# A static job schedule of a fused attention and mixture-of-experts kernel: order of the first batch, deadlines for turned keys, units a step, places after the last step

### Which function is being tuned?

```python
# attention: batch 4, heads 8, seq 576, head_dim 64
scores = scale * np.matmul(q, k.transpose(0, 1, 3, 2))
kth = np.partition(scores, -32, axis=-1)[..., -32:-31]
scores = np.where(scores >= kth, scores, -1e9)
attn = softmax(scores)                       # denominator + 1e-9
x = (attn @ v) as [B, S, 512]
# mixer, d_ff 1024
x_prev = x shifted by one token
xk = mu_k * x + (1 - mu_k) * x_prev          # xr the same with mu_r
k = np.maximum(xk @ w_k, 0.0)
x = sigmoid(xr @ w_r) * (k * k @ w_v)
# experts: 8, logits from w_gate; a local gate lets a token keep the expert of the token before it
out[b, s] = p[e] * (np.maximum(x[b, s] @ w1[e], 0.0) @ w2[e])
```

### What was edited?

In the first batch the short chunk is attended second, and that batch's tokens are cut into five blocks where they were four. Keys and queries of a later batch may be turned from one batch ahead on, two slots after the pair that held their buffer was turned; a deadline six steps ahead of their batch puts them first, and until then other jobs go first. Up to four mixing units a slot are laid out, where it was two. The denominators are made on ScalarE, where GpSimd made them. Behind the last step the places A and B hold 1.7 and 2.6 us of jobs; they had no bound there. In the last block the logits come ahead of the rows.

```diff
--- before.py
+++ after.py
@@ -31,7 +31,7 @@
 
 
 CPB = FULL + 1
-ORDER = [[0, 1, 2, 3, 4] for _ in range(B - 1)] + [[4, 0, 1, 2, 3]]
+ORDER = [[0, 4, 1, 2, 3]] + [[0, 1, 2, 3, 4] for _ in range(B - 2)] + [[4, 0, 1, 2, 3]]
 STEPS = [(b, c, p) for b in range(B) for c in ORDER[b] for p in range(PAIRS if c < FULL else PAIRS // 2)]
 NSTEPS = len(STEPS)
 SPB = NSTEPS // B
@@ -51,7 +51,9 @@
 
 BLOCKS = []
 for _b in range(B):
-    if _b < B - 1:
+    if _b == 0:
+        _cuts = [(0, 128, 0), (513, 576, 4), (128, 256, 1), (256, 384, 2), (384, 513, 3)]
+    elif _b < B - 1:
         _cuts = [(0, 128, 0), (128, 256, 1), (256, 384, 2), (384, 576, 4)]
     else:
         _cuts = [(513, 576, 4), (0, 128, 0), (128, 256, 1), (256, 384, 2), (384, 513, 3)]
@@ -101,6 +103,8 @@
 ROOM = {"A": 2.9, "B": 2.9}
 BUSY = {"A": 2.3, "B": 2.0}
 ENDS = {"A": 3, "B": 3}
+
+TAIL = {"A": 1.7, "B": 2.6}
 KQ_FIRST = [(kind, g, 0) for g in range(2) for kind in "KQT"]
 
 
@@ -111,24 +115,23 @@
     finished, drained, mixed, squared, scaled = {}, {}, {}, {}, {}
     todo = []
     for g in range(2, B * PAIRS):
-        ready = g - 2 if g < PAIRS else (g // PAIRS - 1) * SPB + 3 * (g % PAIRS) + 4
-        todo += [(kind, g, 0, ready) for kind in "KQT"]
+        todo += [(kind, g, 0, max(0, (g // PAIRS - 1) * SPB)) for kind in "KQT"]
     for q in range(B * CPB):
         todo.append(("X", q, 0, chunk_end(q) + 3))
     for i, (b, t0, n, q) in enumerate(BLOCKS):
         for kind, total in (("k", FC), ("r", DC), ("v", DC)):
             todo += [(kind, i, x, 0) for x in range(packed(i, total)[1])]
-        for f in range(CH):
-            if f in logits_of(i):
-                todo.append(("g", b * CH + f, i, 0))
-        if logits_of(i):
-            todo.append(("l", i, 0, 0))
+        rows = [("g", b * CH + f, i, 0) for f in logits_of(i)]
+        logits = [("l", i, 0, 0)] if rows else []
+        todo += rows + logits if i < NBLK - 1 else logits + rows
     rank = {"K": 0, "Q": 0, "T": 0, "X": 1, "l": 2, "g": 2, "v": 2, "r": 2, "k": 2}
     todo.sort(key=lambda j: (rank[j[0]],))
 
     def available(job, k, place):
 
         kind, at, x, ready = job
+        if kind in "KQT" and (k, place) < (loaded_at.get(at, NSTEPS), ""):
+            return False
         if k < ready or kind == "X" and k == ready and place != "B":
             return False
         if kind == "X":
@@ -143,16 +146,22 @@
             return all(scaled.get((i, y), k) < k for y in range(packed(i, DC)[1]))
         return True
 
+    def needed(g):
+
+        return g // PAIRS * SPB + g % PAIRS * (1 if ORDER[g // PAIRS][0] < FULL else 0) - 6 - (2 if g < PAIRS else 0)
+
+    loaded_at = {g: 0 for g in range(4)}
     started = None
     k, room = 0, 0.0
     while todo or started:
         for place in "AB":
             done = 0
-            room = min(room, 0.0) + ROOM[place]
-            ends = ENDS[place] if k <= NSTEPS else 99
-            while ends > 0 and (room > 0 or k > NSTEPS) and (started or todo):
+            room = min(room, 0.0) + (ROOM if k < NSTEPS else TAIL)[place]
+            ends = ENDS[place]
+            while ends > 0 and room > 0 and (started or todo):
                 if started is None:
-                    job = next((j for j in todo if available(j, k, place)), None)
+                    can = [j for j in todo if available(j, k, place)]
+                    job = next((j for j in can if j[0] not in "KQT" or k >= needed(j[1])), next(iter(can), None))
                     if job is None:
                         break
                     todo.remove(job)
@@ -167,6 +176,8 @@
                     started = None
                     ends -= 1
                     finished[job[:3]] = (k, place)
+                    if job[0] == "T":
+                        loaded_at[job[1] + 2] = k + 2
                     where = (k, ("A1", "A2", "A3")[min(done, 2)]) if place == "A" else (k, "B") if done == 0 else (k + 1, "C")
                     done += 1
                     evict.setdefault(where, []).append(len(order) - 1)
@@ -176,7 +187,7 @@
                         squared[job[1], job[2]] = at
                     if job[0] == "v":
                         scaled[job[1], job[2]] = at
-        free = 2 if k <= NSTEPS else DC
+        free = DC
         for i, (b, t0, n, q) in enumerate(BLOCKS):
             for c in range(DC):
                 if free and (i, c) not in mixed and drained.get(("X", q, 0), k + 1) <= k and all(
@@ -515,14 +526,6 @@
                     wait(pool, relu_done, 2 * n + t + 1)
                     nc.gpsimd.tensor_tensor(P[n % 2][:, t, :], SC[n % 3][:, t, :], P[n % 2][:, t, :], ALU.subtract).then_inc(sub_done, 1)
 
-            def denominators(n):
-
-                i = SEEN[n]
-                cols = columns(n)
-                wait(pool, o_ready, n + 1)
-                wait(pool, rc_done, i - 1)
-                nc.gpsimd.tensor_scalar(DEN[:, i % 2, 0:cols], OS[:, i % 2, 0:cols, D], 1e-9, None, ALU.add).then_inc(den_done, 1)
-
             def normalize(n):
 
                 i = SEEN[n]
@@ -601,8 +604,6 @@
                     add_mix(*u)
                     if n + 2 < len(MIX_AT[k]):
                         difference(*MIX_AT[k][n + 2])
-                if k - 2 in SEEN:
-                    denominators(k - 2)
                 products(k, "B")
 
 
@@ -674,6 +675,14 @@
                 wait(act, pv_done, n + 1)
                 wait(act, norm_done, i - 1)
                 nc.scalar.activation(OS[:, i % 2, 2 * p:2 * p + 2, :], PO, ACT.Copy).then_inc(o_ready, 1)
+
+            def denominators(n):
+
+                i = SEEN[n]
+                cols = columns(n)
+                wait(act, o_ready, n + 1)
+                wait(act, rc_done, i - 1)
+                nc.scalar.activation(DEN[:, i % 2, 0:cols], OS[:, i % 2, 0:cols, D], ACT.Copy, bias=1e-9).then_inc(den_done, 1)
 
             def mix_terms(i, c):
 
@@ -759,6 +768,8 @@
                     outputs_out(k - 2)
                 for u in MIX_AT.get(k, []):
                     mix_terms(*u)
+                if k - 2 in SEEN:
+                    denominators(k - 2)
                 job_evicts(k, "B")
```

### Where does the old version spend its time?

The page is one execution under the profiler, slowest core; times in us unless marked ns, Lnnn a source line. Parts: engine busy times, 40 slices in busy tenths (PEclk is TensorE's granted clock), DMA queues, the critical chain, the costliest instruction groups (busy, mean ns, idle before and its releaser), DMA issues.

```text
span 1185.5 us, 25480 instructions
## 1 busy us (share of the span) xinstructions
PE 1096.7 (93%) x9916; PEld 935.7 (79%) x9917; DVE 798.2 (67%) x1649; ACT 539.8 (46%) x899; POOL 441.6 (37%) x561
## 2 busy tenths in 40 slices
PE   5999999899999999999999999974799999999996
PEld 3888898888888888888898899973677777777774
DVE  6999999999999989999999997004322121221211
ACT  3656766766766666766675666220011111111110
POOL 1235555455544545545464455330211121111111
PEclk8999999999999999999999899985799999999998
DMA  6810010200110200000000000008432723421110
GB/s 139 257 27 17 22 28 8 60 16 22 35 28 9 54 22 22 14 9 2 14 8 2 15 2 9 8 14 327 156 123 85 251 94 141 160 87 35 34 35 4
DMA packets 81748, 71.00 MB, mean 60 GB/s; under 512 B 61992, under 2 KB 61992, under 8 KB 81643
## 3 DMA queue, kind: packets, MB, share of 16 engines
q1 hardware_dynamic: 77586, 58.26, 15.8%
q0 software_dynamic: 4000, 11.28, 2.9%
q10 hardware_dynamic: 56, 0.02, 0.0%
HBM read 60.08 MB, written 11.27 MB: 60 GB/s over the span
## 4 chain that ended last, share of the span: by engine, by line
PE 83%; ACT 5%; SPq 4%; issue 4%; POOL 1%; DMA 1%; DVE 1%; ACTq 0%; POOLq 0%; DVEq 0%
PE PM L1105 17%; PE SIX L1223 14%; PE PM L1102 11%; PE PM L1230 10%; PE SIX L1057 8%; PE SIX L1043 6%; PE SIX L1028 5%; PE PM L1135 5%; PE SIX L1230 2%; SPq L433 1%; PE PM L1120 1%; SPq L421 1%; ACT BIG L667 1%; SPq L432 1%; ACT P L650 1%
## 5 line engine op out<-in xcount | busy, mean ns | idle before, releaser
L838 DVE MAX8 TOP<-BIG 128x8 f32<-128x576 f32 x576 | 406.4, 745 | 17.4 <-ACT BIG L661 17.1
L847 DVE MATCH_REPLACE8 BIG<-TOP,BIG 128x576 f32<-128x576 f32 x432 | 316.9, 740 | 0.0
L516 POOL TENSOR_TENSOR P<-BIG,P 128x576 f32<-128x576 f32 x144 | 202.9, 1430 | 79.3 <-ACT P L650 78.9
L1105 PE MATMUL PM<-XM,WMIX 128*128 128x128 f32 (+3 forms) x1632 | 215.9, 288 | 7.9 <-POOL XM L551 4.2
L1105 PEld LDWEIGHTS PM<-XM,WMIX 128*128 128x128 f32 x1632 | 203.1, 193 | 11.4 <-issue 4.3
L977 DVE TENSOR_SCALAR WMIX<-SIX 128x512 f32<-128x512 f32 x22 | 15.2, 692 | 238.7 <-PE SIX L1223 238.7
L1102 PE MATMUL PM<-KSQ,WMIX 128*128 128x128 f32 (+3 forms) x1088 | 141.9, 286 | 0.1
L1102 PEld LDWEIGHTS PM<-KSQ,WMIX 128*128 128x128 f32 x1088 | 134.2, 191 | 1.4 <-ACT XROW L727 0.2
L1230 PE MATMUL PM<-BIG,WMIX 128*128 x288 | 126.6, 592 | 0.0
L661 ACT ACTIVATE BIG<-SIX 128x1152 f32<-128x1152 f32 x72 | 81.5, 1132 | 85.9 <-PE SIX L1028 77.6
L650 ACT ACTIVATE P<-BIG,NB 128x576 f32<-128x576 f32 x144 | 103.1, 766 | 5.9 <-DVE NB L824 5.9
(11 more groups left out here) (128 smaller groups left out, 1205.0 us busy)
## 6 DMA issues: line engine op xcount, KB each, us to landing
BIG<-in_moe_w SPq DMA_DIRECT2D x16, 2048.0 KB, 13.3
x_rows<-XROW SPq DMA_DIRECT2D x24, 192.0 KB, 2.0
BIG<-in_k SPq DMA_DIRECT2D x32, 128.0 KB, 2.5
BIG<-in_q SPq DMA_DIRECT2D x32, 128.0 KB, 2.5
BIG<-in_v SPq DMA_DIRECT2D x32, 128.0 KB, 2.4
WMIX<-in_moe_w_k SPq DMA_DIRECT2D x1, 2048.0 KB, 8.8
WMIX<-in_moe_w_v SPq DMA_DIRECT2D x1, 2048.0 KB, 14.1
WMIX<-in_moe_w_r SPq DMA_DIRECT2D x1, 1024.0 KB, 10.7
```

The lines of the kernel that those rows point to most:

```text
L516: nc.gpsimd.tensor_tensor(P[n % 2][:, t, :], SC[n % 3][:, t, :], P[n % 2][:, t, :], ALU.subtract).then_inc(sub_done, 1)
L838: nc.vector.max(TOP[:, n % 2, t, 8 * r:8 * r + 8], src[:, t, :]).then_inc(top, 1)
L847: nc.vector.match_replace(WK[:, t, :], TOP[:, n % 2, t, 8 * r:8 * r + 8], src[:, t, :], NEG).then_inc(top, 1)
L1105: last = nc.tensor.matmul(o, (wk if kind == "k" else wr)[:, c, f * 128:(f + 1) * 128], XM[:, at % 2, "kr".index(kind), c, 0:n], start=(c = ...
```

### What were the times without the change?

| | before |
|---|---|
| median of the runs | 1194.9 us |
| profiled execution | 1187.39 us, span 1185.5 us |
| PE (TensorE) busy | 1096.7 us, 93% |
| DVE (VectorE) busy | 798.2 us, 67% |
| ACT (ScalarE) busy | 539.8 us, 46% |
| POOL (GpSimd) busy | 441.6 us, 37% |
| MAX8, all 576 | 406.4 us, 745 ns each |
| MATCH_REPLACE8, all 432 | 316.9 us, 740 ns each |
| idle matmuls (L1135), all 554 | 79.1 us |
| granted TensorE clock, mean | 0.961 of full speed |

### What did the forecast say?

VectorE was taken to bound the attention stretch, then TensorE's backlog to set the end. A 15.5 us early stall less 13 us gained at the end gave +2.5 us, about 1197.5 us, range 1188 to 1206.

### Faster or slower?

Run time went up by 2.6%.

The changed kernel takes 1222.7 us, the median of 4 runs (1219.8 to 1224.3), beside 1194.5 us for the kernel before on the same chip (4 runs, 1190.2 to 1195.2): a ratio of 1.026, 95% interval 1.0229 to 1.0292. It is slower by 28 us.

A forecast was written before the change was run, and what follows sets the result against it.

The forecast's parts named there:

- The early stall: Start of attention: TensorE waits about 18 us for heads 8 and 9's load; VectorE stalls 14 to 17 us.
- four mixing units a step: Last batch: each block is ready a step sooner, worth about 6 us of backlog.
- The end: After VectorE's end: last block starts about 36 us later instead of 47.9; with a better clock, a 13 us gain.
- moving a 10.88 us block behind the last multiplication by the values: After VectorE's end: the 10.88 us block moves behind that multiplication, so the last chunk leaves attention and is mixed earlier.
- The early short block: Batches 1 and 2: it fills slack they have anyway, so it should not reach the end.

### Why was the prediction wrong?

The forecast was +2.5 us, 1197.5 us with a range of 1188 to 1206; the median came out at 1222.7 us, 28.2 us above before. The direction held, the size did not.

**The main cause.** Keys and queries of the first two batches are turned too early, with the next scores behind them on TensorE in program order: twice before their loads have landed, and a third time, with the loads landed, two pairs of heads in one slot. VectorE, which sets the pace of the attention steps, stood 5.24, 15.88 and 3.35 us in the first 95 us, 24.5 us in all. With only the old starting steps put back for heads 4 to 15, these waits were gone and the changed kernel took 1196.2 us, 6.6 us above the kernel before on that chip (1189.6), where the whole change is 28.2 us above; with the new rule for turning keys and queries as the only change, the kernel before took 1213.5 us, 24 us more.

**The early stall: the right mechanism, the term too small.** The prediction read that the load for heads 8 and 9 is issued at about 50 us while TensorE would come for it near 38, and put the stall at 14 to 17 us. TensorE came at 42.7, stood 13.94 us, and the scores of step 4 reached VectorE at 72.2 us where 66 to 69 was forecast. VectorE's wait for them, 15.88 us, lies within the forecast all the same, because VectorE was itself 5.24 us late by then. What was left out: heads 6 and 7 are moved from step 1 to step 0 in the same way, ahead of the scores of step 2 (5.24 us); heads 12 to 15 are turned in one slot, ahead of the scores of step 6 (3.35 us); and TensorE runs slowly behind a stand. From 56 to 72 us the granted clock was 0.61 (0.79 before), so mostly the lower of its two levels, 1.2 of 2.4 GHz:

```profile
56.00:72.00 16.00, 13.33 (x99) 10.91 (x100) 0.35 (x1) 6.36 (x12) 2.80 (x2) 0.61 0.49 111
```

(The columns are the stretch and its length, busy us of PE, PEld, DVE, ACT and POOL with instruction counts, granted clock, DMA share and GB/s.) Keys and queries turned right behind the stand took 1.94 us there and 1.04 us later, at 81.09 us. The Trainium skill, TensorE: Matmul & The Clock Gate, What's actually happening, says that "the default state is throttled, and activity releases the throttle"; this trace agrees on the release: 1.00 was granted again from 95 to 125 us, when TensorE was busy throughout. It does not show the default, for 1.00 was granted in the first 3.5 us too, ahead of the first matmul.

**The step that failed: waits were priced at the start alone, and four mixing units a step were given a gain and no price.** The prediction counted 6 us for blocks ready a step sooner and nothing against it, and nothing for the turning rule behind the first stall. The waits of VectorE behind the first 100 us grew from 5.8 to 29.5 us. Four units alone, in the kernel before, brought them to 14.3 us; the turning rule alone to 9.8 us; two units put back in the changed kernel brought 29.5 down to 13.7 us, the old turning rule brought it to 19.4. The two parts add 8.5 and 4.0 us by themselves, and the whole change adds 23.7. Neither part explains the 23.7 by itself. The trace shows how they meet: three short turning jobs share two PSUM banks, ScalarE empties the first behind four units, whose exchange with GpSimd takes 3.5 us, and TensorE stands 3.42 us with the next scores behind it; VectorE then waited 5.94 us. Three such waits make 17.4 us. With two units put back, TensorE's longest stand for that emptying is 1.9 us. ScalarE has time to spare on average (546.5 us busy of 1220.8); the place of the emptying in its order is what costs.

**The end: the right sum, the wrong split.** A gain of 13 us was forecast, 14.5 came: 71.5 to 57.0 us from VectorE's last step to routing, with the last block starting 32.1 us behind it where 36 was forecast. But the prediction gave about half of that to moving a 10.88 us block behind the last multiplication by the values. The short last places alone gave 1.5 us, four units alone 5.7 us, and all parts but the turning rule 14.4 us. The last block starts when both its mixing and the backlog are done. Short places alone turn the last chunk 15 us sooner, but the backlog lasts until 45.1 us; four units alone shorten the backlog, but TensorE stands 4.19 us for the mixing. Neither alone gives the gain; whether the other parts, such as the logits ahead of the rows in the last block, add to it was not taken apart.

**What held and what stays open.** The early short block was said to do nothing for the end; no run took it alone. With the old turning rule in the changed kernel the later waits were 5.1 us above those of four units alone; the short block, the fifth block and the denominators on ScalarE were not taken apart, so the cause of these 5.1 us is open.

**The sum, measured.** Early waits 24.5, later waits 23.7 more, the first scores 0.7 and about 1 us of the rest (slower subtractions less shorter waits for denominators) make 49.8 us; less 14.5 us at the end, that is the 35.3 us between the two profiled spans.

### What carries over to other kernels?

A job with slack in a static order costs nothing only if all that it waits for is there: look up when its load is issued and what stands behind it on the same engine before moving it earlier. When a slot gets more work of one kind, ask where that work sits in each engine's order and whose buffers are emptied behind it; the mean busy share does not tell. At the end of a pipeline the last piece starts at the later of two times, its own chain and the backlog ahead of it, so shortening one alone shows little.

### What did the runs show of the hardware that was not expected?

Two stands of TensorE of some ten microseconds cost more than their length: the granted clock was 0.62 from 20 to 38 us, 0.71 from 38 to 56 and 0.61 from 56 to 72, and the keys and queries turned right behind them took 1.94 us both times, where they took 1.06 us in the kernel before behind a stand of 0.98 us. Not all of the slow stretch goes with the long stand: the multiplication by the values that took 2.44 us at 62 us took as long in the kernel before, at 60.7 us behind stands of under 1 us, and 1.39 us elsewhere. A stand of 2 us can be followed by the same: with the short last places alone, TensorE stood 2.12 us for GpSimd shortly before the last but one block, and that block's k and r took 12.92 us at a granted clock of 0.84 where they took 10.88 us at 1.00 in the kernel before. One mixing unit's exchange between ScalarE and GpSimd has a period of 1.1 us (L696 at 259.76 and 260.86 us), most of it GpSimd's two sums and its difference. And medians of the unchanged kernel moved between 1189.6 and 1194.5 us from job to job, so each ratio here is to the runs beside it.
